# Layer two's second chunk: ramp and square on ScalarE and a minimum on VectorE, in place of clip, square and multiply

**Profiler page.** The page is one execution under the profiler, slowest core; times in us unless marked ns, Lnnn a source line. Parts: engine busy times, 40 slices in busy tenths (PEclk is TensorE's granted clock), DMA queues, the critical chain, the costliest instruction groups (busy, mean ns, idle before and its releaser), DMA issues.

```text
span 1054.2 us, 11838 instructions
## 1 busy us (share of the span) xinstructions
PE 1011.8 (96%) x4397; PEld 825.0 (78%) x4397; DVE 798.9 (76%) x823; ACT 680.5 (65%) x959; POOL 201.9 (19%) x191
## 2 busy tenths in 40 slices
PE   8898899999999999999989999999999999999996
PEld 7786688888888888888867868877776786887885
DVE  4546777777766866854578898898889889888885
ACT  5565667767777677665755656566565666566653
POOL 2214233443333400030022050022004004000000
PEclk9899899999999999999999999999999999999998
DMA  6515144244254140063430011110210201100112
GB/s 175 120 38 95 46 115 96 81 104 115 79 142 115 55 100 1 1 217 118 164 100 1 1 41 21 21 40 4 37 41 1 41 1 38 28 14 1 21 21 37
DMA packets 160477, 65.45 MB, mean 62 GB/s; under 512 B 142626, under 2 KB 149924, under 8 KB 160420
## 3 DMA queue, kind: packets, MB, share of 16 engines
q1 hardware_dynamic: 156356, 48.51, 19.3%
q0 software_dynamic: 3584, 15.73, 4.0%
q10 hardware_dynamic: 480, 0.46, 0.2%
HBM read 40.70 MB, written 23.99 MB: 61 GB/s over the span
## 4 chain that ended last, share of the span: by engine, by line
PE 72%; DVE 13%; ACT 7%; issue 4%; SPq 2%; DMA 2%; POOL 0%; DVEq 0%; ACTq 0%
PE S L1044 37%; PE U L1028 33%; DVE G L842 3%; DVE H L837 2%; ACT G L571 2%; DVE H L817 2%; ACT keep L536 2%; DVE extra L832 2%; PE U L995 2%; SPq L271 2%; ACT extra L551 2%; DVE H L825 1%; DVE VF L799 1%; DVE extra L852 1%; PE S L979 0%
## 5 line engine op out<-in xcount | busy, mean ns | idle before, releaser
L1044 PE MATMUL S<-G,W_down 128*128 128x512 f32 (+2 forms) x2304 | 571.7, 390 | 11.5 <-DVE G L842 11.5
L1044 PEld LDWEIGHTS S<-G,W_down 128*128 128x128 f32 x2304 | 434.8, 189 | 101.9 <-DVE G L842 12.6
L1028 PE MATMUL U<-VF,W_up 128*128 128x512 f32 (+1 forms) x1848 | 468.6, 393 | 19.4 <-ACT keep L536 8.4
L1028 PEld LDWEIGHTS U<-VF,W_up 128*128 128x128 f32 x1848 | 343.9, 188 | 107.1 <-ACT keep L536 17.0
L842 DVE TENSOR_TENSOR G<-H,G 128x1024 fp32r<-128x1024 f32 (+3 forms) x208 | 245.4, 1180 | 109.9 <-ACT G L571 108.9
L536 ACT ACTIVATE keep<-U 128x512 f32<-128x512 f32 (+1 forms) x352 | 207.6, 590 | 186.5 <-PE U L1028 186.2
L571 ACT ACTIVATE G<-H 128x1024 fp32r<-128x1024 f32 (+3 forms) x208 | 200.8, 985 | 8.7 <-DVE H L837 6.2
L551 ACT ACTIVATE extra<-extra,half 128x1024 f32<-128x1024 f32 (+1 forms) x96 | 109.3, 1139 | 117.5 <-DVE extra L832 117.3
L837 DVE SCALAR_TENSOR_TENSOR H<-H,extra 128x1024 f32<-128x1024 f32 (+1 forms) x96 | 124.1, 1302 | 35.0 <-ACT extra L551 35.0
L825 DVE TENSOR_TENSOR H<-U,keep 128x1024 f32<-128x1024 f32 (+1 forms) x88 | 107.2, 1218 | 46.6 <-ACT keep L536 45.5
L817 DVE TENSOR_TENSOR H<-U,keep 128x1024 f32<-128x1024 f32 (+1 forms) x88 | 106.7, 1213 | 30.7 <-PE U L1028 20.4
(11 more groups left out here) (75 smaller groups left out, 348.5 us busy)
## 6 DMA issues: line engine op xcount, KB each, us to landing
ready_up<-G POOLq DMA_DIRECT2D x8, 896.0 KB, 3.9
W_up<-ready_up SPq DMA_DIRECT2D x8, 896.0 KB, 5.1
extra<-in_f_logit_dram SPq DMA_DIRECT2D x44, 128.0 KB, 3.3
extra<-in_x_dram SPq DMA_DIRECT2D x44, 128.0 KB, 3.4
middle<-sent SPq DMA_DIRECT2D x22, 256.0 KB, 2.8
V<-middle SPq DMA_DIRECT2D x5, 1024.0 KB, 5.2
out_dram<-extra SPq DMA_DIRECT2D x40, 128.0 KB, 2.7
ready_down<-G POOLq DMA_DIRECT2D x8, 512.0 KB, 2.9
```

What stands on the lines that cost most here:

```text
L1028: mm = nc.tensor.matmul(U[:, bank, 0:w], w_form(j, wp, a), v_form(stage, vp, b), start=fresh and i == 0, stop=i == 2, skip_group_check=True)
L1044: mm = nc.tensor.matmul(S[:, 2 * d + h, 0:w], W_down[:, j, wp, at], g_of(u, e, gp)[:, h * w:(h + 1) * w], start=j == 0 and e == 0 and k == ...
```

**Timings so far.**

| | us |
|---|---|
| median of 3 runs | 1055.88 |
| lowest and highest run | 1053.82, 1056.85 |
| the profiled execution | 1056.29 |
| its span, first to last instruction | 1054.2 |
| TensorE busy in the span | 1011.8 |
| VectorE busy | 798.9 |
| ScalarE busy | 680.5 |
| GpSimd busy | 201.9 |

**Task.**

```python
# gate f = lower_bound + (1 - lower_bound) * sigmoid(f_logit)
h = f[:, t] * h + (1 - f[:, t]) * x[:, t]          # y[:, t] = h
# layer one
h = x @ w_in;  g = max(0.01 * h, h);  x = g @ w_out
# layer two
h = x @ w_in
g = where(h >= 1, h, where(h <= -1, 0, (h + 1)**2 / 4))
out = g @ w_out
```

**Patch.** The second chunk's clip and its bias-and-scale square go. In their place ScalarE makes relu(0.5 h + 0.5) from H, as soon as the sum is there, and squares that in place; VectorE's last step takes the minimum of it and max(h, 1) where it multiplied. For h at or above 1 the square is at least h, so that the minimum is h; below, max(h, 1) is 1, and the square is at most 1. The first chunk is left as it is.

```diff
+            def ramp(u):
+                act.wait_ge(s_sum, 2 * (u - PLAIN) + 1)
+                if u > SECOND:
+                    act.wait_ge(s_bent, chunk(u - 1 - SECOND, 0))
+                nc.scalar.activation(square_of(u, 0), h_of(u, 0), ACT.Relu, bias=half[:, 0:1], scale=0.5
+                                     ).then_inc(s_ramp, 1)
+
+            def square_ramp(u):
+                act.wait_ge(s_ramp, u - SECOND + 1)
+                nc.scalar.activation(square_of(u, 0), square_of(u, 0), ACT.Square).then_inc(s_square, 1)
+
-            def bend(u, e):
-                act.wait_ge(s_clip, chunk(u - SECOND, e))
+            def bend(u):
+                e = 1
+                act.wait_ge(s_clip, u - SECOND + 1)
...
-                    bend(u - 1, 1)
+                    bend(u - 1)
...
-                    bend(u, 0)
+                    ramp(u)
+                    square_ramp(u)
...
-            def clip(u, e):
-                dve.wait_ge(s_sum, 2 * (u - PLAIN) + e + 1)
+            def clip(u):
+                e = 1
+                dve.wait_ge(s_sum, 2 * (u - PLAIN) + 2)
...
                 nc.vector.scalar_tensor_tensor(out=h, in0=h, scalar=1.0, in1=square_of(u, e),
-                                               op0=ALU.max, op1=ALU.mult).then_inc(s_bent, 1)
+                                               op0=ALU.max, op1=ALU.min if e == 0 else ALU.mult).then_inc(s_bent, 1)
...
-                    clip(u, 0)
-                    clip(u, 1)
+                    clip(u)
```

More of the change, by code:

```diff
@@ L182, in build @@
         s_clip = sem("s_clip")
+        s_ramp = sem("s_ramp")
         s_square = sem("s_square")
```

**Predicted.** TensorE, busy 96% of the span, was taken as the bound, so only its stalls could be won. Terms 12.0 - 0.65 + 1.8 + 1.1 + 0.75 = 15.0 us, from 1056.29: 1041.3, given as 1041.2; range 1035 to 1051.

**Effect.** Run time went down by 1.3%.

The changed kernel takes 1042.41 us (median of 4 runs, 1041.43 to 1043.13), the kernel before 1055.87 in the same comparison: 13.5 us less, a ratio of 0.9874 with a 95% interval of 0.9857 to 0.9892. The forecast was 1041.2 us. The profiled execution took 1042.07 us, its span is 1039.9, 14.3 us under the span before. The function table is loaded once, as before (1.28 us).

What follows compares the result with a forecast made beforehand.

Steps and rivals of the forecast that it cites:

- The stages: Four layer-two stages beside a GpSimd block for the next stage: 3.05 us gained in each, 12.0 taken in all.
- the second unit: Layer two's second unit: the first unit's ramp, behind two output copies on ScalarE, delays product 7; 0.65 us lost.
- the units behind it: Three units after layer two's second, beside GpSimd's first block: about two thirds of 2.7 us of stalls go, 1.8 gained.
- the end: Last unit to the end: ramp and square finish 0.8 us earlier, so the final matmuls come earlier; 0.75 us gained.
- The loop: Quiet unit: ramp and square fill ScalarE's gap, ending 0.4 us after the first matmul; keep M1 0.34 us earlier.
- The units with transposes: Two units per stage with added output transposes, 0.61 us over: their stalls and j=2's 0.14 go, 0.75 us taken.
- Turns with GpSimd: Unit j=1, where VectorE and GpSimd alternate: one clip turn fewer, 11.7 us against 13.48, 1.75 us saved per stage.
- Unit j=0: First unit counted in a stage: VectorE reaches the first quadratic 0.5 us earlier; 10.65 us, 0.45 saved per stage.
- rival D: Every unit: ScalarE's queue becomes the loop, 22 us slower, 1078, or 1094 with extra table loads; chance of both 0.04.

Runs made afterwards that it cites:

- doubling the clip: The changed kernel with the first chunk clipped twice, giving VectorE its 48 clips back while ScalarE's ramp still waits for the sum alone: 1051.52 us, ratio 0.9967.
- the repeated run: The changed kernel once more, unaltered: 1042.55 us, ratio 0.9889.
- the run with the last unit alone: The kernel before, with ramp, square and minimum in the last unit of all and nowhere else: 1053.49 us, ratio 0.9981.
- the run with the square alone: The changed kernel without the ramp, the second chunk's square made straight from H with scale and bias, VectorE's minimum kept: 1040.22 us, ratio 0.987.
- With both chunks: The changed kernel with the first chunk too by ramp, square and minimum, so no clips on VectorE and 48 more ramps on ScalarE: 1061.69 us, ratio 1.007.

**Why the prediction was right, and where not.**

The mechanism held: the ramp started in ScalarE's gap behind keep U3, and the removed clip was one turn beside GpSimd. That the total came within 1.2 us of the forecast is in part luck. The stages gave 10.6 us for 12.0 and the second unit lost 1.9 for 0.65, while the units behind it gave 0.7 and the end 1.75 us more than forecast; most of the end's surplus is a clock that the prediction didn't have. The forecast's last step has a slip besides: 15.0 us from 1056.29 is 1041.3, and 0.4 lower for the median is 1040.9, not 1041.2.

**The loop.** Right in order and nearly in numbers. Keep M1 at 0.88 us after the unit's first matmul, as worked out; ramp and square end at 0.21 us (forecast 0.4, with 0.05 between them; it is 0.02: 723.78 + 1.15 and on to 724.95). The units with transposes fell to 10.20. The 0.14 us over 10.20 in j=2, which were to go, stayed (10.33 to 10.35), and the same amount went in j=5 instead. That what the quiet units and those with transposes gained comes from ScalarE's earlier start and not from VectorE's 0.65 us is what doubling the clip showed; the prediction had put both down to it together.

**Turns with GpSimd.** j=1 was forecast at 11.7 us and measured at 11.78. The order of the turns was nearly the one written down. Of the 7.0 us counted for it 6.6 came, as a stage gained 1.6 to 1.7, not 1.75. That the removed clip is one turn is shown by the doubled clip; that the turns are GpSimd's, by moving its block.

**Unit j=0.** Forecast 10.65, measured 10.51 in three stages and 11.96 in one. That step failed to see how close two things stand. In the one stage:

```profile
698.84 1.22 DVE L831 TENSOR_TENSOR H<-U,keep 128x1024 f32<-128x1024 f32 x1 [0.84 <-ACT keep L537]
...
699.91 1.29 POOL L446 TENSOR_TENSOR V<-V 128x512 f32<-128x512 f32 x1 [69.96 <-DMA V<-middle]
699.98 2.31 DVE L857 TENSOR_TENSOR G<-H,G 128x1024 fp32r<-128x1024 f32 x1
```

In the others VectorE's G difference is first, in the stage shown further up by 0.17 us (784.97 against 785.14), and takes 1.22 us; here GpSimd's sum is first, by 0.07, and the difference takes 2.31. VectorE's sum comes 0.35 us late in this stage, its idle time ahead 0.84 us against 0.49. The stage is the same one in the repeated run, 11.83 us; with GpSimd's block away it is 10.87, so 0.35 us are VectorE's lateness and 1.1 the lost turn. Why VectorE is late just there wasn't tried; the instruction loading that the repeat's expectation names is not shown. The two stood as close before the change:

```profile
790.39 1.22 DVE L842 TENSOR_TENSOR G<-H,G 128x1024 fp32r<-128x1024 f32 x1
790.69 2.06 POOL L445 TENSOR_TENSOR V<-V 128x512 f32<-128x512 f32 x1 [73.54 <-DMA V<-middle]
```

Over the four stages VectorE led by 0.01 to 0.30 us before, and by 0.04 to 0.17 in the three good stages of the change; both start 0.5 to 0.7 us earlier. And the turn is lost without the change too: in the run with the last unit alone, where these units are the kernel before's, GpSimd was first by 0.01 and by 0.16 us in two stages. There j=0 took 12.25 and 12.04 us, and the next unit got the time back. In the change it didn't (j=1 11.86 against 11.79), so that a turn lost by a few hundredths now costs 1.1 us, and 1.0 in the run with the square alone.

**The opening.** Forecast 0.65 us lost in the second unit; 0.58 by the square alone. Product 7 starts 6.98 us into the unit against 6.41, 0.57 later, as forecast. The other 1.3 us are a stretch at half clock that this trace has and the trace before has not, and that runs without the ramp have too. The three units after it gained 2.5 us, not 1.8: they are within 0.14 us of 10.20 now, so the stalls beside GpSimd's first block were all but gone.

**The end.** The term that was sized wrong: 0.75 against 2.5. The path from the earlier square was right, and gave 1.0 us (the pause fell from 1.85 to 0.89 us). The other 1.55 are the clock. The row of before showed 24 matmuls in 7.06 us, 0.29 us each, where the twelve of a row elsewhere come at 0.227; I took that for given instead of asking what the clock did.

**ScalarE as the bound.** The argument against rival D held for one chunk and not for two. It had two parts: when ramp and square end (0.4 us into the unit, rival D taking over beyond 1 us), and ScalarE's sum of busy time. With both chunks the sum, 8.1 of 10.4 us, would still have let the change pass; it is the place that decides, as the second square ends 3.73 us into the unit (768.77 against 765.04).

**What to carry to other kernels.**

Moving work to the engine that waits pays where the work fits into the very gap that it leaves; its total of idle time says nothing of that, as the second ramp showed with the same instruction at another place. An instruction beside GpSimd's can cost 1.7 us instead of 0.7, so take away, or move apart, what runs there first: holding GpSimd's pieces back was worth another 6 us, and with one sum to a unit, and the first unit's ramp moved ahead, 9. And when a pause of TensorE is shortened, look at the granted clock behind it, before and after.

**What the runs showed of the hardware.**

VectorE and GpSimd took turns by whole instructions: whichever came second ended 0.1 to 0.2 us less than one normal length after the other's end. In the fence of unit j=0 above GpSimd's sum ends at 701.20, and the G difference, 1.22 us when alone, at 702.29. Clips, quadratics and G differences do so, but not the sums that read PSUM (1.18 to 1.23 us in every trace).

A pause of TensorE of 1.75 to 1.85 us at the end was followed by half clock in three traces of three, one of 0.82 to 1.51 us in none of nine. In layer two's second unit pauses of 2.16 and 2.17 us were followed by it in five traces of seven, with one code as with another.

Executions differ before the change can act: layer two's second unit starts between 529.9 and 535.7 us in the twelve traces, and no edit touches anything before layer two's first unit, which lasts 10.96 to 10.98 us in all of them. So two profiled totals say little of a few us, and the unit lengths above say more.
